# Attention and routed experts on one core: the value products of a pair of heads stand behind the next tile's scores

## The diff under test

On PE, `values(pr - 1, 1)` goes from behind the transposes of tile 0 to behind the scores of tile 2, ahead of the transposes of tile 1. `values(pr, 0)` goes from behind the transposes of tile 2 to behind the scores of tile 4, ahead of the transposes of tile 3. In tiles 1 and 3 the shared chunk is turned last instead of in the middle. `turn_output(pr, 0)` goes from tile 3 to tile 4. On ACT, tiles 1 and 3 get a new order: the exponentials of the next tile first, then `copy_values`, `copy_b` and `copy_shared`. DVE, POOL and SP keep their order. No instruction is added or taken away.

```diff
--- before.py
+++ after.py
@@ -651,18 +651,27 @@
                 nc.scalar.copy((pv1[:], pv2[:, P:3 * P])[g], ps_pv[:, TAIL:TAIL + 2 * P]).then_inc(pv_copied, 1)
             for u in range(-1, ITEMS + 2):
                 pr, t = tile_of_item(u)
-                if t == 1 and pr:
-                    copy_values(pr - 1, 1)
-                if t == 3 and 0 <= pr < NPAIR:
-                    copy_values(pr, 0)
-                if 0 <= u < ITEMS:
-                    copy_shared(u)
-                if u + 1 < ITEMS:
-                    exponential(u + 1, 0)
-                if 0 <= u < ITEMS and t < FULL:
-                    copy_b(u)
-                if u + 1 < ITEMS and (u + 1) % QT < FULL:
-                    exponential(u + 1, 1)
+                if t in (1, 3):
+                    if u + 1 < ITEMS:
+                        exponential(u + 1, 0)
+                        if t + 1 < FULL:
+                            exponential(u + 1, 1)
+                    if t == 1 and pr:
+                        copy_values(pr - 1, 1)
+                    if t == 3:
+                        copy_values(pr, 0)
+                    if u < ITEMS:
+                        copy_b(u)
+                        copy_shared(u)
+                else:
+                    if 0 <= u < ITEMS:
+                        copy_shared(u)
+                    if u + 1 < ITEMS:
+                        exponential(u + 1, 0)
+                    if 0 <= u < ITEMS and t < FULL:
+                        copy_b(u)
+                    if u + 1 < ITEMS:
+                        exponential(u + 1, 1)
 
 
             act.wait_ge(route, 4)
@@ -1078,8 +1087,7 @@
                                                         stop=hd == 1 and part is qlo and o + n == HALF)
                     last.then_inc(scored, 1)
 
-            def turn_probs(u):
-                pr, t = tile_of_item(u)
+            def turn_first(u):
                 pe.wait_ge(exped, heads_done(u, 0))
                 if u:
                     pe.wait_ge(copied_a, u)
@@ -1087,13 +1095,26 @@
                     last = nc.tensor.transpose(ps_t[:, 0, P * kb:P * (kb + 1)], sm[:, u % 2, P * kb:P * (kb + 1)],
                                                ident[:])
                 last.then_inc(turned_a, 1)
+
+            def turn_second(u):
+                pe.wait_ge(exped, heads_done(u, 1))
+                if full_before(u):
+                    pe.wait_ge(copied_b, full_before(u))
+                for kb in range(FULL):
+                    last = nc.tensor.transpose(ps_t[:, 1, P * kb:P * (kb + 1)],
+                                               sm[:, u % 2, S + TAIL + P * kb:S + TAIL + P * (kb + 1)],
+                                               ident[:])
+                last.then_inc(turned_b, 1)
+
+            def turn_shared(u):
+                pr, t = tile_of_item(u)
+                pe.wait_ge(exped, heads_done(u, 1))
                 if u:
                     pe.wait_ge(copied_s, u)
                 if t in (1, 3) and u > 1:
                     pe.wait_ge(pv_copied, 2 * pr + t // 2)
                 o0 = 2 * P + 2 * TAIL
                 if t < FULL:
-                    pe.wait_ge(exped, heads_done(u, 1))
                     nc.tensor.transpose(ps_pv[:, o0:BANK], sm[:, u % 2, P * FULL:P * FULL + 2 * TAIL],
                                         ident[:]).then_inc(turned_s, 1)
                 else:
@@ -1102,14 +1123,6 @@
                         last = nc.tensor.matmul(ps_pv[:, o0 + D * hd:o0 + D * (hd + 1)], sm[:, u % 2, k0:k0 + P],
                                                 ident[:, D * hd:D * (hd + 1)], start=True, stop=True)
                     last.then_inc(turned_s, 1)
-                if t < FULL:
-                    if full_before(u):
-                        pe.wait_ge(copied_b, full_before(u))
-                    for kb in range(FULL):
-                        last = nc.tensor.transpose(ps_t[:, 1, P * kb:P * (kb + 1)],
-                                                   sm[:, u % 2, S + TAIL + P * kb:S + TAIL + P * (kb + 1)],
-                                                   ident[:])
-                    last.then_inc(turned_b, 1)
 
             def values(pr, g, done):
 
@@ -1151,15 +1164,22 @@
                 pr, t = tile_of_item(u)
                 if u + 1 < ITEMS:
                     scores(u + 1)
+                if t == 1 and pr:
+                    values(pr - 1, 1, 2 * pr - 1)
+                if t == 3 and 0 <= pr < NPAIR:
+                    values(pr, 0, 2 * pr)
                 if 0 <= u < ITEMS:
-                    turn_probs(u)
-                if t == 0 and pr:
-                    values(pr - 1, 1, 2 * pr - 1)
-                if t == 2 and 0 <= pr < NPAIR:
-                    values(pr, 0, 2 * pr)
+                    turn_first(u)
+                    if t in (1, 3):
+                        turn_second(u)
+                        turn_shared(u)
+                    else:
+                        turn_shared(u)
+                        if t < FULL:
+                            turn_second(u)
                 if t == 1 and pr:
                     turn_output(pr - 1, 1)
-                if t == 3 and 0 <= pr < NPAIR:
+                if t == FULL and 0 <= pr < NPAIR:
                     turn_output(pr, 0)
             pe.wait_ge(logged, NPAIR)
             pe.wait_ge(copied_a, ITEMS)
```

## The program it belongs to

```python
scores = scale * np.matmul(q, k.transpose(0, 1, 3, 2))
...
scores = scores + bias.transpose(2, 0, 1)[None, :, :, :]
scores = scores - np.max(scores, axis=-1, keepdims=True)
attn = np.exp(scores)
attn = attn / (np.sum(attn, axis=-1, keepdims=True) + 1e-09)
return np.matmul(attn, v).astype(np.float32)
...
        e = fresh_e if s == 0 or local_gate[b, s] < 0.5 else prev_e
        h = np.maximum(x[b, s] @ w1[e], 0.0)
        out[b, s] = p[e] * (h @ w2[e])
```

## Baseline

| | us |
|---|---|
| median of 3 runs (727.0 to 727.16) | 727.08 |
| the profiled execution's own time | 727.54 |
| its span in the trace | 725.7 |
| attention in that span | about 74 to 371 |
| PE busy, share of the span | 657.4, 91% |
| DVE busy, ACT busy, POOL busy | 377.1, 341.0, 196.4 |

### Its profile

The page is one execution under the profiler, slowest core; times in us unless marked ns, Lnnn a source line. Parts: engine busy times, 40 slices in busy tenths (PEclk is TensorE's granted clock), DMA queues, the critical chain, the costliest instruction groups (busy, mean ns, idle before and its releaser), DMA issues. The chain is left out here.

```text
span 725.7 us, 13847 instructions
## 1 busy us (share of the span) xinstructions
PE 657.4 (91%) x4323; PEld 525.1 (72%) x4323; DVE 377.1 (52%) x781; ACT 341.0 (47%) x705; POOL 196.4 (27%) x172
## 2 busy tenths in 40 slices
PE   4776799999999999999955799999999999999994
PEld 1222678888888888888735688888888888888883
DVE  4998465555555555555757632269523432222220
ACT  4896656666666666666530342267424422222221
POOL 3000344444444444445511011113211121111101
PEclk9998999999999999999985699999999999999998
DMA  3997814447544444444074824146411111111100
GB/s 81 209 226 168 180 33 99 99 99 203 111 98 99 99 99 98 98 99 98 16 252 159 304 86 146 43 159 252 146 43 43 36 44 43 43 43 43 43 0 1
DMA packets 68183, 77.04 MB, mean 106 GB/s; under 512 B 46767, under 2 KB 47279, under 8 KB 68144
## 3 DMA queue, kind: packets, MB, share of 16 engines
q1 hardware_dynamic: 63392, 64.58, 34.2%
q0 software_dynamic: 4080, 11.54, 4.9%
q10 hardware_dynamic: 672, 0.44, 0.2%
HBM read 69.06 MB, written 11.27 MB: 111 GB/s over the span
## 5 line engine op out<-in xcount | busy, mean ns | idle before, releaser
L791 DVE CUSTOM_DVE_ANT_0 sm<-ps_s,bias 128x576 f32<-128x576 f32 x128 | 91.7, 754 | 68.8 <-PE ps_s L1063 68.8
L611 ACT ACTIVATE sm<-sm,negmax 128x576 f32<-128x576 f32 x144 | 111.9, 778 | 7.0 <-DVE negmax L791 6.9
L1238 PE MATMUL ps_pv<-w2hi,hThi 128*128 128x512 f32 x200 | 80.5, 402 | 1.3 <-DVEq L980 1.3
L1000 DVE TENSOR_TENSOR hTlo<-ps_s,hThi 128x512 fp32r<-128x512 f32 x50 | 32.2, 686 | 95.1 <-ACT hThi L725 95.1
L1238 PE MATMUL ps_pv<-w2hi,hTlo 128*128 128x512 f32 x200 | 78.3, 392 | 0.0
L1238 PE MATMUL ps_pv<-w2lo,hThi 128*128 128x512 f32 x200 | 78.0, 390 | 0.0
L1134 PE MATMUL ps_pv<-pT,vt 128*64 128x320 f32 (+1 forms) x512 | 69.2, 410 | 4.3 <-DVE pT L814 0.6
L506 POOL CAST ksplit<-raw 128x1152 fp32r<-128x1152 f32 x15 | 17.2, 1146 | 204.8 <-DMA raw<-in_kq_dram 204.8
L1216 PE MATMUL ps_s<-w1hi,xThi 128*128 128x512 f32 x200 | 66.1, 412 | 7.2 <-DVE w1lo L967 3.7
L558 POOL DMA_INDIRECT out_dram<-ysb,sidx x25 | 26.7, 1070 | 153.0 <-ACT ysb L732 153.0
L717 ACT ACTIVATE hsb<-ps_s 128x512 f32<-128x512 f32 x25 | 14.9, 598 | 113.1 <-PE ps_s L1216 113.1
(11 more groups left out here) (180 smaller groups left out, 1279.0 us busy)
## 6 DMA issues: line engine op xcount, KB each, us to landing
w1raw<-in_moe_w_dram SPq DMA_DIRECT2D x18, 1024.0 KB
w2raw<-in_moe_w_dram SPq DMA_DIRECT2D x18, 1024.0 KB
raw<-in_kq_dram SPq DMA_DIRECT2D x32, 432.0 KB, 5.3
bias<-stage SPq DMA_DIRECT2D x32, 288.0 KB, 4.6
raw<-in_kq_dram SPq DMA_DIRECT2D x32, 128.0 KB, 5.1
vt<-in_v_dram SPq DMA_DIRECT2D x32, 128.0 KB, 2.5
tokens_dram<-xl SPq DMA_DIRECT2D x64, 64.0 KB, 1.7
bias_tail<-stage SPq DMA_DIRECT2D x4, 144.0 KB, 2.4
```

The costliest lines, as they stand in the source:

```text
L611: nc.scalar.activation(probs, probs, ACT.Exp, scale=-1.0, bias=negmax[:, u % 2, hd:hd + 1], accum_out=sums[:, pr % 2, 2 * t + hd:2 * t + h ...
L791: nc.vector.tensor_tensor_reduce(sm[:, u % 2, S * hd:S * (hd + 1)].rearrange("p (a c) -> p a c", a=2), ps_s[:, hd, :, 0:HALF], bias.rearra ...
L1000: V.tensor_tensor(hTlo[:, 4 * i:4 * i + 4, :].rearrange("p k t -> p (k t)"), ps_s[:, 1, i, :], hThi[:, 4 * i:4 * i + 4, :].bitcast(F32).re ...
L1238: last = nc.tensor.matmul(ps_pv[:], h[:, f, :], w[:, f, :], start=f == 0 and h is hThi and w is w2hi, stop=f == KF - 1 and h is hTlo)
```

## A guess before measuring

PE's queue was taken to bound the attention. A steady pair gains 0.5 us: +1.7 to pair 1, -6.5 over thirteen pairs, -2.0 at the end, together -6.8, taken as 720.5 us; range 718.8 to 728.3, the forecast's own 718.8 to 722.7.

## Timing with the edit

The edit saved 1.5% of the run time.

| | before | after |
|---|---|---|
| median, us | 727.04 (726.13 to 727.16) | 714.97 (713.36 to 721.69) |
| the profiled execution's own time | 727.54 | 713.36 |
| its span | 725.7 | 711.5 |

The ratio is 0.985, with a 95% interval of 0.982 to 0.988. The time fell by 12.1 us; I had forecast 6.6, and 718.8 as the low end of the range. The sign was right and the size was not.

The account below looks back on a forecast made before the run.

Parts of the forecast that it names:

- Steps 1 and 4: Steady pair: turn_output behind tile 4's transposes gains 0.48 us; shared chunk last is covered by 0.2, in the middle costs 0.2.
- Steps 2 and 3: Products of tiles 2 to 4 behind tile 2's scores lose 0.05 and 0.02 us; tiles 0 and 1's behind tile 4's gain 0.09.
- D: Rival: no steady-pair gain, as products followed by transposes drain 0.5 us longer per pair; 727.8, with the hold 732.3 us; chance 0.07.
- Step 5: ACT's new order costs nothing; SP's load and split chain loses about 1 us of cover at no cost, bound about 0.5.
- Steps 6 and 7: POOL holding DVE's denominators: first boundary loses 2.2 us; at the last, denominators ask 0.1 us before POOL, with little loss.
- the distance: Last boundary: start of pair 14's denominators less start of POOL's 4.6 us subtraction; forecast to go from 0.97 to -0.1 us.
- my formula: Last boundary: denominators' lag behind POOL's subtraction shrinks by twice the 0.5 us gain per pair and about 0.1.
- A: Rival: POOL's hold of denominators at the last boundary stays, costing 4.5 us; 724.8 us; chance 0.18.
- B: Rival: last-boundary hold stays and TensorE's clock falls to 1.2 GHz, costing 2.4 us more; 727.2 us; chance 0.20.
- C: Rival: last-boundary hold stays and the clock falls at both boundaries; 729.6 to 731.6 us; chance 0.08.

Follow-up runs that it names:

- e3: Kernel before, with only the products of tiles 0 and 1 behind tile 4's scores, tile 3's shared chunk last and ACT's new order there: 721.9 us, ratio 0.992.
- e4: Kernel before, with only the products of tiles 2 to 4 behind tile 2's scores, tile 1's shared chunk last and ACT's new order there: 731.3 us, ratio 1.007.
- e10: Changed kernel with tile 2's last score matmul written as two, of 224 and 64 columns: four times, 712.9, 713.0, 715.6 and 723.7 us.
- e9: Changed kernel without the 1e-9 addition in denominators, and with SP issuing query and key loads sooner: 711.2 us, ratio 0.979.
- e1: Kernel before, with only turn_output(pr, 0) moved from behind tile 3's transposes to behind tile 4's: 722.3 us, ratio 0.993.
- e2: Changed kernel with turn_output(pr, 0) back behind tile 3's transposes: 728.3 us, ratio 1.001.
- e5: Changed kernel with the shared chunk of tiles 1 and 3 turned in the middle again, copied ahead of copy_b: 728.1 us, ratio 1.001.
- e11: Kernel before, without the addition of 1e-9 to the sums of the exponentials in denominators: 725.1 us, ratio 0.998.
- a1: Changed kernel run once more, unedited, for its spread: six executions of 712.6, 713.0, 713.5, 714.9, 715.3 and 719.4 us.
- e8: Changed kernel without the addition of 1e-9 to the sums of the exponentials, the reciprocals reading the sums themselves: 712.0 us, ratio 0.980.

## Looking back

### Why the prediction was wrong, step by step

**What bounds the kernel**: right. PE's queue set the time of the attention in every trace, and every change of a pair's time was a hole in it.

**Steps 1 and 4**: right. `turn_output` brought 0.48 us in its final place (0.35 alone), and the shared chunk is covered by 0.17 us. The other end of step 4 was too low: some 0.2 us for a chunk in the middle turned out as 0.35 in tile 1 and 0.18 in tile 3.

**Steps 2 and 3**: this is the failed step. I said the holes around the products are "drains at the change of width, which a move doesn't take away", and gave the move of tiles 0 and 1 0.09 us (bounds 0 to 0.1), that of tiles 2 to 4 a loss of 0.02. The drain in front of the products isn't tied to the width alone. Measured against the same group of weights without products behind it (medians over the pairs), it is 0.36 us behind transposes, 0.23 behind tile 2's scores, and 0.09 behind tile 4's, which end in a 64-column matmul. So the entries gained 0.27 and 0.13 us, where I had 0.09 and -0.02: 0.33 of the 0.47 that were missing. That it is what stands in front that sets the wait is shown by e3, e4 and e10; why, is not. My figures came from the ends of matmuls in the earlier trace rows, which are modelled ends, and from one gap of 0.09 us between such an end and a weight load; no row showed products behind scores. The prediction named that gap in D, for the way out, where nothing changed, and not for the way in. The rest is small: the first group of tile 1's transposes, now behind products, is issued in 0.39 instead of 0.46 (0.07; in tile 3 it was 0.39 before too), each run of products takes 0.03 less (0.06), the ACT chain is 0.06 shorter, and the wait in step 2 took 0.12 and not 0.05 (-0.07). No experiment took these small terms apart. Step 3's bounds were drawn from the same reading as its value, so the range inherited the mistake 13 times. The low end was also added up wrongly: the prediction left drains of 0.38 and 0.27 us at the moved products, and with both gone thirteen pairs gain another 8.5 us, which gives 712, not 719. (It also counts five idle stretches where its own description gives six, which changes nothing.)

**Step 5**: ACT's order cost nothing in a steady pair, as said. The part on SP's and POOL's chain ("no cost", bound 0.5) was exceeded: 0.97 and 0.29 us of waits for the split, since a pair shorter by 0.97 takes twice the cover that I allowed for. With the loads issued sooner (e9) these waits are gone.

**Steps 6 and 7**: right in what happened, and at the last boundary partly by luck. The first boundary lost 2.1 us (19.16 less 17.08), where I had 2.2. At the last the distance went from +0.97 to -0.31 and -0.05 us in the two traces of the changed kernel. With pairs 0.97 us shorter my formula gives -1.07, so it is off by 0.8 and 1.0 us. In e1 and e2, whose pairs are 0.35 and 0.47 us shorter, the 2 x gain of the formula gives +0.27 and +0.03 (less still with its 0.1), and the traces have +0.63 and +0.41. So the formula has the direction and not the size; had it erred by a few tenths more, the hold would have stayed. PE's waits for POOL tie the two engines together and may be why the distance came out near zero, but no run separates that. What the rivals A, B and C name exists: A's hold in e3 (4.5 us), B's fall of the clock in e4 and e5, C's two falls in e2. They did not decide this median, because the gain per pair was larger than I thought.

**What I left out**: the expert stage, -1.9 us. Between the last turning of products and the end, eight traces in which the low clock of that stage lasted as in the earlier trace rows took 355.7 to 356.9 us, and six in which it came back sooner took 354.8 to 355.1. The kernel before without the addition (e11) has the sooner one, and the second trace of the changed kernel (a1) the later one, so it isn't tied to the moved products. It is luck of this execution, and not a gain.

### What to carry to other kernels

A stall that no row puts down to a releaser has a price that depends on both neighbours; if the change gives it a new neighbour, the bounds have to reach from zero to the whole stall, and be multiplied by how often it comes. Work that needs nothing of another engine is cover: list every delay that it hides, rare ones included, before moving it, because here a 2 to 4.5 us delay at two of sixteen boundaries could undo a gain of 0.5 us in each of the others. And where two engines come to within a few tenths of a microsecond at one resource, take the loser's instruction away rather than move it: e8 did, and gave both the lower time and the narrow one.

### What was not expected of the hardware

- Half-width weights behind full-width matmuls waited 0.36, 0.23 or 0.09 us by what the last one was (128-column transposes, 288 and 64 columns of scores); full-width weights behind half-width matmuls waited 0.38 to 0.49 us in every order that was run.
- A one-source DVE instruction over 9 elements was held as long as POOL's subtraction or cast lasted (up to 4.53 us), asking 0.02 us too late; asking 0.05 us sooner it took 0.16 us. Reciprocals over 8 elements took 0.19 to 0.20 us beside the same POOL work; none of the 48 of e8, e9 and e11 took longer. The Trainium skill ("SBUF — State Buffer", section "SBUF: two separate sides") gives the exclusive lock, for some kinds of VectorE instructions, kept for the whole instruction by whoever starts first. The traces agree for the addition, and the reciprocals here were never held by it.
- Idles of PEld of 1.9 to 4.1 us at a boundary stood next to a fall of the clock to 1.2 GHz in ten traces (a1 and e1 to e9, at pair 0, at the last boundary or at both), and not in others with the same idle: 3.7 us ahead of pair 1 brought no fall in the profiled execution of the changed kernel and 3.4 us none in e10, while 2.5 us did in e8 and 3.4 us in the second trace of the changed kernel.
